# Splitting the hidden vector of an expert layer before its transposes, and an older order of side work in the attention stage

## The edit

Before, ScalarE writes relu(h) to `hs`, TensorE transposes it once, ScalarE copies the high part out of the transposed bank and VectorE subtracts to get the low part. After it, ScalarE writes the high part of relu(h) as fp32r, VectorE the low part, and TensorE transposes both, with an fp32r identity, into two banks. Each is then copied out. The products of the second layer are issued in another order, with the same number of them. In the attention stage the first loads come in another order, the side work of the first half batch is one unit earlier, and GpSimd pools both parts of v in units 1 and 2 of the half batch before.

```diff
 def side_work(g):
-    i = u - 1 if hb == 0 else u
-    if 0 <= i < 8 and hb + 1 < NHB:
-        work.append(("turn", hb + 1, i))
+    if u < 8 and hb + 1 < NHB:
+        work.append(("turn", hb + 1, u))
...
             load_qk(0)
-            load_qk(1, [0])
             load_v4(0)
-            load_qk(1, [1])
             load_vl(0)
+            load_qk(1)
...
             for pr in range(HP):
                 pool_q(0, pr)
-            pool_v(0, 0)
+                pool_v(0, pr)
...
-                if u == 1 and hb < NHB:
-                    pool_v(hb, 1)
                 if hb + 1 < NHB:
+                    if u in (1, 2):
+                        pool_v(hb + 1, u - 1)
...
-                    if u == 6:
-                        pool_v(hb + 1, 0)
...
+            act.activation(ident_r[:, :], ident[:, :], ACT.Copy).then_inc(ident_done, 1)
...
                 def relu(n):
                     act.wait_ge(h_done, 2 * j + n + 1)
-                    act.activation(hs[:, n * 512:(n + 1) * 512], bank[n][:, :], ACT.Relu).then_inc(h_relu, 1)
+                    act.activation(hsh[:, n * 512:(n + 1) * 512], bank[n][:, :], ACT.Relu).then_inc(h_relu[0], 1)
...
+                def relu_lo(n):
+                    cols = slice(n * 512, (n + 1) * 512)
+                    dve.wait_ge(h_relu[0], 2 * j + n + 1)
+                    dve.scalar_tensor_tensor(hsl[:, cols], bank[n][:, :], 0.0, hsh[:, cols].bitcast(F32), ALU.max,
+                                             ALU.subtract).then_inc(h_relu[1], 1)
+
                 def h_lo(n):
-                    cols = slice(n * 512, (n + 1) * 512)
-                    dve.wait_ge(hTh_done, 2 * j + n + 1)
-                    tt(hTl[:, cols], bank[2 + 4 * n][:, :], hTh[:, cols].bitcast(F32), ALU.subtract
-                       ).then_inc(hTl_done, 1)
+                    dve.wait_ge(hT_turned, 2 * j + n + 1)
+                    dve.tensor_copy(hTl[:, n * 512:(n + 1) * 512], bank[3 + 4 * n][:, :]).then_inc(hTl_done, 1)
 
                 chunks(0, 2)
+                relu_lo(0)
                 h_lo(0)
                 chunks(2, 4)
+                relu_lo(1)
+                x_lo(j + 1)
                 h_lo(1)
-                x_lo(j + 1)
                 chunks(4, CPE)
...
                     def turn_h(n):
-                        pe.wait_ge(h_relu, 2 * j + n + 1)
-                        for c in range(4):
-                            mm = pe.transpose(bank[2 + 4 * n][:, c * P:(c + 1) * P],
-                                              hs[:, n * 512 + c * P:n * 512 + (c + 1) * P], ident[:, :])
+                        for i, h in enumerate((hsh, hsl)):
+                            pe.wait_ge(h_relu[i], 2 * j + n + 1)
+                            for c in range(4):
+                                mm = pe.transpose(bank[2 + 4 * n + i][:, c * P:(c + 1) * P].bitcast(F32R),
+                                                  h[:, n * 512 + c * P:n * 512 + (c + 1) * P], ident_r[:, :])
                         mm.then_inc(hT_turned, 1)
 
-                    def down_hi(ks):
+                    def down_part(ks):
                         for kf in ks:
                             if kf % 4 == 0:
                                 pe.wait_ge(hTh_done, 2 * j + kf // 4 + 1)
+                                pe.wait_ge(hTl_done, 2 * j + kf // 4 + 1)
                             x = slice(kf * P, (kf + 1) * P)
-                            pe.matmul(bank[5][:, :], hTh[:, x], w2h[:, kf, :], start=kf == 0, stop=False)
-                            pe.matmul(bank[5][:, :], hTh[:, x], w2l[:, kf, :], start=False, stop=False)
...
+                            mm = three(bank[5][:, :], hTh[:, x], hTl[:, x], w2h[:, kf, :], w2l[:, kf, :],
+                                       kf == 0, kf == KF - 1)
...
                     pe.wait_ge(y_copied, j + 1)
-                    down_hi([0, 1])
+                    down_part([0, 1])
                     turn_h(1)
-                    down_hi([2, 3])
-                    down_lo([0, 1, 2, 3])
-                    down_hi([4, 5, 6, 7])
-                    down_lo([4, 5, 6, 7])
+                    down_part([2, 3])
+                    down_part([4, 5, 6, 7])
```

More of the change, by code:

```diff
@@ L202, in build @@
         ident = sb("ident", "misc", [P, P])
+        ident_r = sb("ident_r", "misc", [P, P], F32R)
         wg = sb("wg", "misc", [P, KD, E2])
@@ L310, in build @@
         xTl = sb("xTl", X, [P, DM], F32R)
-        hs = sb("hs", X, [P, F])
+        hsh = sb("hsh", X, [P, F], F32R)
+        hsl = sb("hsl", X, [P, F], F32R)
         hTh = sb("hTh", X, [P, F], F32R)
@@ L348, in build @@
         kd0_done = sem("kd0_done")
+        ident_done = sem("ident_done")
         pool_chain = sem("pool_chain")
@@ L406, in build @@
         h_done = sem("h_done")
-        h_relu = sem("h_relu")
+        h_relu = [sem("h_relu_hi"), sem("h_relu_lo")]
         hT_turned = sem("hT_turned")
@@ L470, in _, with load_qk @@
                 sp.sem_inc(out_dma[i], 16)
-            def load_qk(hb, prs=range(HP)):
+            def load_qk(hb):
                 b, h0 = hb // 2, hb % 2 * 4
-                for pr in prs:
+                for pr in range(HP):
                     for src, dst, landed in ((q, qraw, q_in), (k, kraw, k_in)):
@@ L1486, in _ @@
             pe.wait_ge(route_done, 1)
+            pe.wait_ge(ident_done, 1)
             turn_slot(0)
```

## What the kernel has to compute

```python
# attention, B=4, H=8, S=576, D=64: pooled by 4, plus a band of |i-j| < 4
q_d, k_d, v_d = (t.reshape(B, H, Sd, 4, D).mean(axis=3) for t in (q, k, v))
out = np.repeat(softmax(q_d @ k_d.T / 8) @ v_d, 4, axis=2) + softmax(masked(q @ k.T / 8)) @ v
# routed experts, D=512, E=8, F=1024: one expert e for each token
h = np.maximum(x[b, s] @ w1[e], 0.0)
out[b, s] = p[e] * (h @ w2[e])
# mixer over tokens (576 -> 256 -> 576), then over channels (512 -> 1536 -> 512)
u = x + (np.maximum(x.T @ w_tok1, 0.0) @ w_tok2).T
out = u + np.maximum(u @ w_ch1, 0.0) @ w_ch2
```

## Where the time went without the edit

| what | value |
|---|---|
| profiled execution, its time | 952.06 us |
| its span | 950.2 us |
| busy PE, PEld | 854.1 us (90%), 710.9 us (75%) |
| busy DVE, ACT, POOL | 455.8 us (48%), 346.8 us (36%), 222.5 us (23%) |
| from 0 to 40 us: PE, POOL busy | 27.38 us, 28.48 us |
| from 330 to 360 us (experts): PE, DVE, ACT busy | 29.88 us, 10.81 us, 9.94 us |
| activations that make hs (L891) | 46, which is two in each of 23 slots |
| TensorE's wait for hs (L1515), all slots | 1.9 us |

### One profiled run, no edit

The page is one execution under the profiler, slowest core; times in us unless marked ns, Lnnn a source line. Parts: engine busy times, 40 slices in busy tenths (PEclk is TensorE's granted clock), DMA queues, the critical chain, the costliest instruction groups (busy, mean ns, idle before and its releaser), DMA issues.

```text
span 950.2 us, 13283 instructions
## 1 busy us (share of the span) xinstructions
PE 854.1 (90%) x4424; PEld 710.9 (75%) x4425; DVE 455.8 (48%) x880; ACT 346.8 (36%) x866; POOL 222.5 (23%) x344
## 2 busy tenths in 40 slices
PE   5889898777139999999999995999999999999998
PEld 3666667654128888878887884898999988999997
DVE  6896968877355436153565526512112343121211
ACT  5576666744214525253554425111111211111110
POOL 6886867752011221211221210000000000000000
PEclk9999999999659999999999997999999999999999
DMA  9657786400425346162665334000101010000000
GB/s 158 118 101 181 148 197 133 112 7 1 165 94 187 123 142 210 44 209 79 206 212 188 116 127 156 1 1 12 55 1 67 1 67 1 1 34 1 34 1 34
DMA packets 94157, 88.44 MB, mean 93 GB/s; under 512 B 63197, under 2 KB 69011, under 8 KB 94111
## 3 DMA queue, kind: packets, MB, share of 16 engines
q1 hardware_dynamic: 90271, 75.26, 28.7%
q0 software_dynamic: 3840, 12.59, 4.0%
HBM read 72.33 MB, written 15.49 MB: 92 GB/s over the span
## 4 chain that ended last, share of the span: by engine, by line
PE 71%; DVE 14%; DMA 5%; POOL 3%; issue 3%; ACT 2%; SPq 1%; POOLq 0%; ACTq 0%; DVEq 0%
PE bank L1474 16%; PE bank L1476 16%; PE bank L1475 16%; PE bank L1524 4%; PE bank L1531 4%; PE bank L1525 4%; DMA stage<-in_moe_w 2%; PE bank L1515 2%; DVE xT L1049 2%; PE bank L1355 2%; DVE aT L1027 2%; DVE kB L992 2%; DVE nm L1005 1%; PE bank L1382 1%; PE bank L1482 1%
## 5 line engine op out<-in xcount | busy, mean ns | idle before, releaser
L1257 DVE SCALAR_TENSOR_TENSOR h2l<-bank,h2h 128x384 fp32r<-128x384 f32 x72 | 40.2, 558 | 190.0 <-ACT h2h L930 190.0
L930 ACT ACTIVATE h2h<-bank 128x384 fp32r<-128x384 f32 x72 | 35.4, 492 | 229.7 <-PE bank L1476 229.7
L1474 PE MATMUL bank<-uTh,W 128*128 128x384 f32 x288 | 98.1, 340 | 0.0
L1475 PE MATMUL bank<-uTl,W 128*128 128x384 f32 x288 | 97.5, 338 | 0.0
L1476 PE MATMUL bank<-uTh,W 128*128 128x384 f32 x288 | 97.1, 337 | 0.0
L1476 PE MATMUL bank<-W,h2l 128*128 128x512 f32 x216 | 84.5, 391 | 0.0
L1474 PE MATMUL bank<-W,h2h 128*128 128x512 f32 x216 | 84.3, 390 | 0.0
L1475 PE MATMUL bank<-W,h2h 128*128 128x512 f32 x216 | 84.1, 389 | 0.0
L1206 DVE TENSOR_TENSOR W<-stage,W 128x1024 fp32r<-128x1024 f32 x56 | 66.6, 1221 | 26.1 <-ACT W L886 26.1
L886 ACT ACTIVATE W<-stage 128x1024 fp32r<-128x1024 f32 x56 | 57.7, 1054 | 53.6 <-DVE ysb L1224 29.0
L1474 PE MATMUL bank<-W,xTh 128*128 128x512 f32 x184 | 75.4, 410 | 1.6 <-DVE xTl L1184 1.6
(11 more groups left out here) (201 smaller groups left out, 1778.7 us busy)
## 6 DMA issues: line engine op xcount, KB each, us to landing
stage<-in_moe_w SPq DMA_DIRECT2D x56, 512.0 KB, 4.6
vl<-in_v SPq DMA_DIRECT2D x40, 128.0 KB, 3.5
qraw<-in_q SPq DMA_DIRECT2D x32, 144.0 KB, 5.2
kraw<-in_k SPq DMA_DIRECT2D x32, 144.0 KB, 5.3
v<-in_v SPq DMA_DIRECT2D x8, 576.0 KB
ub<-y_dr SPq DMA_DIRECT2D x18, 256.0 KB, 3.8
out<-ob SPq DMA_DIRECT2D x18, 256.0 KB, 2.1
x_dr<-xrow SPq DMA_DIRECT2D x16, 256.0 KB, 3.5
```

Of the source, the lines that this page charges most:

```text
L930: act.activation(dst, bank[bk][:, 0:width], ACT.Relu).then_inc(relu_hi, 1)
L1257: dve.scalar_tensor_tensor(dst, bank[bk][:, 0:width], 0.0, hi.bitcast(F32), ALU.max, ALU.subtract).then_inc(bank_free, 1)
L1474: pe.matmul(ps, ah, bh, start=first, stop=False)
L1475: pe.matmul(ps, ah, bl, start=False, stop=False)
```

## Forecast, written ahead of the run

The prediction took TensorE to bound the expert stage and summed 951 + 20 (transposes) + 7 (first slots) + 4 (attention) = 982 us, lowered to 979 us for possibly cheaper fp32r transposes, with a range of 958 to 993.

## On the chip

Run time went up by 3.0%.

The changed kernel takes 979.21 us (median of 4 runs, 978.88 to 979.85) against 950.57 us before on the same chip: a ratio of 1.0299, 95% interval 1.0286 to 1.031, so 28.6 us slower. The profiled execution took 981.41 us (span 979.5 us), 2.2 us above that median.

The account below looks back on a forecast made before the run.

Parts of the forecast that it names:

- TensorE bounds the expert stage, so what is added to its queue is paid: Expert stage: TensorE is busy 29.9 of 30 us and waits only 1.9 us for the relu, so additions cost in full.
- Eight transposes more cost 0.9 us a slot, 20 us in all: Expert slots: four transposes cost about 0.45 us, so eight more cost 0.9 us, 20 us in 23 slots, at fp32 price.
- the possibility: Expert slots: fp32r transposes may be cheaper than fp32 ones, which pulled the likeliest time from 982 to 979 us.
- the strongest way to a faster kernel: Fp32r transposes at half the fp32 time, VectorE's work hidden, attention gaining 3 us: 948 us; faster by over 0.2%: 0.05.
- No wait in ordinary slots, a wait in first slots, 7 us: Expert stage: low part late behind VectorE's weight chunks, about 0.9 us in each of 8 first slots; ordinary slots without wait.
- Attention loses 8 us at its start and gives half back, 4 us: Attention start: later q and k loads and early pooling before the normalizing delay some 8 us; lighter later units return half.

## Afterwards

### Why the prediction came out right, and which of its terms did not

The change made the kernel 28.6 us slower (950.57 to 979.21 us). The main cause is the split of the hidden vector in front of its transposes: alone, with attention as before, it costs 21.7 us. The change of the attention stage alone costs 6.1 us. Of the split, 12.9 us are eight more transposes in each of 23 slots, which an always busy TensorE pays in full: an ordinary slot, one in which no weights are split, takes 13.09 us and not 12.53.

**TensorE bounds the expert stage, so what is added to its queue is paid: right.** The prediction took this from a stretch of 30 us with 29.9 busy. In the changed kernel 184 matmuls more stand in the trace, and the distance from the first expert transposes to the mixer's grew by 17.9 us, while routing and mixer kept their lengths.

**Eight transposes more cost 0.9 us a slot, 20 us in all: too much, by 7 us.** The term that was mis-sized is this price, which was read from fp32 transposes and carried over to fp32r ones. With all sixteen in fp32 the slot took 13.43 us, 0.90 over before, just what was forecast, and the kernel 986.85 us. In fp32r the slot took 13.09, 0.56 over before. The prediction named the possibility, but let it count for 3 us only. It also called half the price the strongest way to a faster kernel. The type saved about 7 us in the times, and not the 20 that this would have needed.

**No wait in ordinary slots, a wait in first slots, 7 us: right.** In an ordinary slot the low transposes start 0.30 us behind the high ones. In the first slot of an expert, in which VectorE also splits the next expert's weights, the low part of relu(h) stands behind two weight chunks on VectorE and they start about 1 us behind, once 2.8 us. Summed over all slots this is 8.2 us, less the 1.9 us of relu waits of before, so 6.3 us. It came from seven slots with 0.2 to 2.7 us each, and not from eight with 0.9. With VectorE splitting only 16 of the 1024 columns of each chunk, the waits went, the stage was 7.7 us shorter and the kernel 6.6 us faster (972.65 us). Moving the low part up by one chunk brought about 3 us, but TensorE still waited 5.2 us for it (5.6 before that move).

**Attention loses 8 us at its start and gives half back, 4 us: right in kind, too small.** Alone it costs 6.1 us (957.58 against 951.43 us). What was forecast is in the trace: GpSimd, with both pooling steps in front of the normalizing, waits 5.5 us for the second load of v, and TensorE 5.2 us for GpSimd. With the pooling of v put back and all else changed the kernel took 973.97 us, against 973.09 us with all of attention put back: by the times nearly the whole loss is this pooling, and the load order with the earlier side work costs about 1 us. By the traces of these two kernels it costs more, as attention ends 2.8 us later. What the sum left out is TensorE's clock: it was lower behind the wait, and a group of matmuls that took 1.03 us took 1.91. Five traces have this attention stage; between 30 and 40 us they show a granted clock of 0.52, 0.54, 0.59, 0.66 and 0.83, and attention ends 7.8 (at 0.83) to 12.7 us later than before. The four with the larger delays are of executions that took 2.2 to 5.4 us longer than the median of their kernel, so the 11.4 us of the changed kernel's trace are more than the typical cost. In the trace of the attention change alone the delay also shrinks behind attention, from 7.8 us at its end to 5.2 us at the mixer.

On the clock the Trainium skill, "TensorE: Matmul & The Clock Gate", part 1, says that the gate is a two-level one that depends on how busy the array has recently been. The trace agrees: the granted clock was 1.00 between 20 and 30 us and 0.52 between 30 and 40 us, and the wait of 5.2 us ended at 30.6 us.

**That the forecast of 979 us was so near (979.21) is in part luck.** The sum had 7 us too much for transposes and about 1 for first slots, and 2 us too little for attention. With the measured terms it is 951 + 12.9 + 6.3 + 6.1 = 976 us; the forecast had taken 3 us off its 982.

The 3 us between 976 and 979 stay open in part. They are mostly in the split: transposes and waits explain 12.9 + 8.2 - 1.9 = 19.2 us of it, and its times say 21.7 (20.2 to 23.4 by the interval). In the traces the expert stage grew by 17.9 us with both changes, 1.3 less than this sum, and by 19.6 us with the split alone. Of the 1.7 us between these two, 1.4 are in one slot, where both wait 2.3 us for the low part; behind it the granted clock was 1.00 in the first and 0.55 in the second. So the split has a cost in the clock too, which the sum left out and which differs between executions. How large it is in a typical one no run shows.

### What to carry to other kernels

On an engine that is always busy, count the instructions that a change adds and price them by the distance between starts in a stretch without waits, in the data type that they will have: the price from another type was 0.90 us a slot here, where 0.56 was paid. Then look at the queue of every helper engine at the moment when the new result is wanted, not at its average load, because VectorE was about half busy and still a microsecond late behind two long chunks. And put no step that waits for a load in front of work that the busiest engine needs.

### What the runs showed of the hardware

A transpose of 128x128 in fp32r is cheaper than one in fp32: four of them are followed by the next four after 0.30 us against 0.43 us, and eight between 512-column matmuls add 0.73 us against 0.88 us. The length of one in the profile (237 to 248 ns against 272) says little of this. The Trainium skill, "TensorE: Matmul & The Clock Gate", part 4, gives about 275 ns for a 128x128 bf16 transpose inside a kernel; the lengths here agree in size, but four of them went by in 0.30 us, so they overlap and that figure isn't what a queue pays.

A wait of 4.4 to 5.7 us at the start of the kernel cost more than itself, since the granted clock was lower behind it: 0.52 to 0.83 over the same ten microseconds in five traces. Between the two of 0.52 and 0.83 attention ended 3.6 us apart. By estimate 3.1 us of that are the clock, and the wait was 0.8 us shorter in the second. A wait of 2.3 us in the expert stage was followed by 0.55 in one execution and by 1.00 in another.
